# Attention and MoE on one core: a half-width third tile, third tiles turned only where an expert has one, and a last expert pass that ends tile by tile

**Profile.** How to read it: one execution, slowest core, us unless ns; L and a number is a source line. 1 busy time by engine, 2 the same in 40 slices (tenths; PEclk the granted TensorE clock), 3 DMA queues, 4 the chain that set the end, 5 groups by cost and what they waited for, 6 DMA issues and landing times.

```text
span 397.0 us, 8382 instructions
## 1 busy us (share of the span) xinstructions
PE 378.6 (95%) x2990; PEld 327.4 (82%) x2990; DVE 252.9 (64%) x796; ACT 202.7 (51%) x535; POOL 144.4 (36%) x192
## 2 busy tenths in 40 slices
PE   7899999998999999999999999999999999999990
PEld 7688777887877778889998989899999899999970
DVE  6787787799898555967665545556768674441120
ACT  2978788886877425536634415434646444411100
POOL 7549989835743432042250121024051340020002
PEclk9999999999999999999999999999999999999997
DMA  9998999999720121887666356354777673010001
GB/s 167 205 305 208 236 225 233 272 260 211 151 85 34 49 45 52 270 260 245 195 226 201 114 181 223 115 187 147 234 254 227 201 223 132 2 54 17 2 2 70
DMA packets 81314, 64.71 MB, mean 163 GB/s; under 512 B 63982, under 2 KB 63982, under 8 KB 81264
## 3 DMA queue, kind: packets, MB, share of 16 engines
q1 hardware_dynamic: 73600, 52.19, 48.2%
q0 software_dynamic: 3840, 11.03, 8.6%
q10 hardware_dynamic: 3824, 0.80, 1.2%
HBM read 54.56 MB, written 11.02 MB: 165 GB/s over the span
## 4 chain that ended last, share of the span: by engine, by line
PE 76%; POOL 10%; DVE 6%; issue 2%; DMA 2%; ACT 1%; SPq 1%; POOLq 0%; DVEq 0%
PE ps L1472 57%; PE ps L1330 4%; POOL weights_sb L617 4%; PE ps L1303 4%; PE ps L1341 3%; PE ps L1465 3%; PE ps L1269 2%; DMA q_rows<-in_q 2%; POOL probsT L624 2%; PE ps L1311 2%; POOL v_step L605 2%; POOL weights_sb L616 2%; DVE ps L905 1%; DVE probs L918 1%; POOL out L694 1%
## 5 line engine op out<-in xcount | busy, mean ns | idle before, releaser
L1472 PE MATMUL ps<-rowsT_hi,weights_sb 128*128 128x256 f32 (+1 forms) x512 | 120.7, 313 | 0.7 <-DVE rowsT_lo L1156 0.7
L1472 PE MATMUL ps<-weights_sb,hiddenT 128*128 128x512 f32 x480 | 118.3, 392 | 0.8 <-DVE hiddenT L1173 0.8
L1472 PEld LDWEIGHTS ps<-weights_sb,hiddenT 128*128 128x128 f32 x480 | 88.1, 188 | 17.3 <-DVE hiddenT L1173 1.0
L855 ACT ACTIVATE hiddenT<-ps 128x384 fp32r<-128x384 f32 (+1 forms) x64 | 30.6, 479 | 117.3 <-PE ps L1472 110.7
L1472 PEld LDWEIGHTS ps<-rowsT_hi,weights_sb 128*128 128x128 f32 x512 | 87.6, 188 | 2.2 <-DVE rowsT_lo L1156 1.1
L1181 DVE TENSOR_TENSOR weights_sb<-raw,weights_sb 128x1024 fp32r<-128x1024 f32 x56 | 68.5, 1223 | 18.1 <-ACT weights_sb L843 15.2
L1472 PE MATMUL ps<-rowsT_lo,weights_sb 128*128 128x256 f32 (+1 forms) x256 | 79.0, 309 | 0.0
L1173 DVE SCALAR_TENSOR_TENSOR hiddenT<-ps,hiddenT 128x384 fp32r<-128x384 f32 (+1 forms) x64 | 34.5, 539 | 62.1 <-ACT hiddenT L855 62.1
L843 ACT ACTIVATE weights_sb<-raw 128x1024 fp32r<-128x1024 f32 x56 | 58.9, 1052 | 0.2 <-DMA raw<-in_moe_w 0.2
L680 POOL DMA_INDIRECT gathered<-x_rows,src_row x21 | 21.7, 1035 | 95.5 <-DVE weight_now L1167 90.9
L694 POOL DMA_INDIRECT out<-y_sb,dst_row x21 | 24.4, 1161 | 86.9 <-DVE y_sb L1187 82.6
(11 more groups left out here) (173 smaller groups left out, 494.2 us busy)
## 6 DMA issues: line engine op xcount, KB each, us to landing
raw<-in_moe_w SPq DMA_DIRECT2D x64, 512.0 KB, 4.4
q_rows<-in_q SPq DMA_DIRECT2D x16, 256.0 KB, 5.9
v_rows<-in_v SPq DMA_DIRECT2D x16, 256.0 KB, 5.2
x_rows<-x_sb SPq DMA_DIRECT2D x16, 256.0 KB, 4.5
k_rows<-in_k SPq DMA_DIRECT2D x14, 256.0 KB, 6.3
k_rows<-in_k ACTq DMA_DIRECT2D x2, 256.0 KB, 6.7
v_rows<-in_v SPq DMA_DIRECT2D x4, 128.0 KB, 5.9
v_front<-in_v SPq DMA_DIRECT2D x4, 128.0 KB, 6.4
```

Of the source, the lines that this page charges most:

```text
L855: nc.scalar.activation(hiddenT[0][c % RINGED][:, 0:P * size], hiddenT_ps(c, size), ACT.Relu).then_inc(hiddenT_hi, 1)
L1472: ins = te.matmul(dst, left[a], right[c], start=first and n == 0, stop=last and n == 2)
```

**Starting point.**

- median of 3 runs: 398.88 us (398.73 to 399.06)
- the profiled execution: 398.74 us, span 397.0 us
- mean granted TensorE clock: 0.993 of full speed
- PE busy: 378.6 us (95%), 2990 matmuls
- DVE / ACT / POOL busy: 252.9 / 202.7 / 144.4 us
- first layer, matmuls with the rows' high part (L1472): 512, of 256 or 384 columns
- second layer (L1472, 512 columns): 480, mean 392 ns
- tile transposes of the passes (L1465): 92, in turns of 4
- last results: three products on DVE (L1187), one after another: from 385.18 us, 2.07 us together
- first two scatters issued on POOL for them (L694): at 386.72 and 388.01 us

**Reference program.**

```python
def _moe_ref(x, w_gate, w1, w2, capacity):          # x: 2304 x 512
    expert_idx = np.argmax(x @ w_gate, axis=1)
    ...                                             # gate_w; each expert's tokens into disp, up to capacity (576)
    h = np.maximum(np.einsum('ecd,edf->ecf', disp, w1), 0.0)   # 512 -> 1024
    y = np.einsum('ecf,efd->ecd', h, w2)                       # 1024 -> 512
    for i in range(N):
        if keep[i]:
            out[i] = gate_w[i] * y[expert_idx[i], pos[i]]
```

**Change tried.** Pass by pass, the third tile's size is now one of three: none (up to 256 tokens), half (257 to 320) and whole. In the half case the first layer has 320 columns; ScalarE, VectorE and the second layer work on 384 columns and three tiles as ever. A third tile without tokens is not transposed; the semaphores of the turns are now one per tile. The last pass runs the second layer for chunks 5 to 7 tile by tile. In pass 0 the second tile is transposed one chunk of the first tile's second layer earlier, right behind the first; the table work is cut in two, of which the small part is done after chunk 2 of pass 0 and the rest after chunk 2 of pass 1. The size of the next pass's third tile is read at the start of each pass, that of pass 1 at the start of pass 0.

```diff
-            vec.tensor_scalar(third_i[:, :], tiles_of[:, :], float(SIDE), None, ALU.is_ge).then_inc(sizes_ready, 1)
+            counts = late_ranks_ps[:, E * FULL:E * FULL + E]
+            link(vec.tensor_scalar(extra[:, :], counts, float(P * (SIDE - 1)), None, ALU.is_gt))
+            vec.scalar_tensor_tensor(out=third_i[:, :], in0=counts, scalar=float(P * (SIDE - 1) + HALF),
+                                     in1=extra[:, :], op0=ALU.is_gt, op1=ALU.add).then_inc(sizes_ready, 1)
...
                 for c in range(FC):
                     lower(n, c)
-                    if n == 0 and c == 0:
+                    if n == 0 and c == 2:
+                        make_targets()
+                    if n == 1 and c == 2:
                         make_tables()
...
-                last.then_inc(rows_turned, 1)
+                last.then_inc(rows_turned[i], 1)
...
-            def first_layer(n, size, c):
+            def first_layer(n, tokens, c):
                 for d in range(DC):
-                    last = product(hiddenT_ps(c, size), [weights(parity(n), kind, F * d + P * c, P) for kind in (0, 1)],
-                                   [part[:, d, 0:P * size] for part in rowsT[parity(n)]], d == 0, d == DC - 1)
+                    last = product(hiddenT_ps(c, tokens), [weights(parity(n), kind, F * d + P * c, P) for kind in (0, 1)],
+                                   [part[:, d, 0:tokens] for part in rowsT[parity(n)]], d == 0, d == DC - 1)
...
+            def last_chunks(n, size):
+
+                for i in range(size):
+                    for c in range(FC - RINGED, FC):
+                        if i == 0:
+                            pe.wait_ge(hiddenT_ready, n * FC + c + 1)
+                        last = product(y_ps(i), [part[c % RINGED][:, P * i:P * i + P] for part in hiddenT],
+                                       [weights(parity(n), kind, D * c, D) for kind in (2, 3)], False, c == FC - 1)
+                    last.then_inc(y_done[i], 1)
+
-            def step(n, size, c):
+            def step(n, size, c, spared=0):
                 if c < FC:
-                    first_layer(n, size, c)
-                if c >= RINGED - 1:
+                    first_layer(n, P * size - spared, c)
+                by_tiles = isinstance(n, int) and n == E - 1
+                if by_tiles and c == FC + RINGED - 2:
+                    last_chunks(n, size)
+                elif RINGED - 1 <= c < (FC - 1 if by_tiles else FC + RINGED - 1):
                     second_layer(n, size, c - (RINGED - 1))
...
+            def turn_third(n, third):
+
+                with pe.If(third > 0):
+                    turn_rows(n, SIDE - 1)
+                with pe.If(third < 1):
+                    pe.wait_ge(rowsT_ready, tile_count(n, 0))
+                    pe.sem_inc(rows_turned[SIDE - 1], 1)
...
             def group(n, third):
+                after = third_of(n + 1) if n + 1 < E else None
                 for c in range(FC + RINGED - 1):
                     if third is None:
                         step(n, SIDE - 1, c)
                     else:
-                        with pe.If(third > 0):
+                        with pe.If(third > 1):
                             step(n, SIDE, c)
+                        with pe.If(third < 2):
+                            with pe.If(third > 0):
+                                step(n, SIDE, c, HALF)
                         with pe.If(third < 1):
                             step(n, SIDE - 1, c)
...
-                    if c in TURNED_AT and n + 1 < E:
+                    if c in TURNED_AT[:-1] and n + 1 < E:
                         turn_rows(n + 1, c - TURNED_AT[0])
+                    if c == TURNED_AT[-1] and n + 1 < E:
+                        turn_third(n + 1, after)
+                return after
...
             turn_rows(0, 0)
-            first_second_layer(range(FC - 2, FC - 1))
             pe.wait_ge(filled_ready, 1)
             turn_rows(0, 1)
-            first_second_layer(range(FC - 1, FC)).then_inc(first_y_done, 1)
+            first_second_layer(range(FC - 2, FC)).then_inc(first_y_done, 1)
             rows_and_weights(0)
-            group(0, None)
+            pe.wait_ge(sizes_ready, 1)
+            third = group(0, None)
             pe.wait_ge(first_y_ready, 1)
-            pe.wait_ge(sizes_ready, 1)
             for n in range(1, E):
-                third = pe.value_load(third_i[0:1, n:n + 1], min_val=0, max_val=1)
                 rows_and_weights(n)
-                group(n, third)
+                third = group(n, third)
```

More of the change, by code:

```diff
@@ L120, in attention_moe @@
         first_y_ps = ps[:, 5, :]
-        hiddenT_ps = lambda c, size: ps[:, c % RINGED, 0:P * size]
+        hiddenT_ps = lambda c, tokens: ps[:, c % RINGED, 0:tokens]
         y_ps = lambda i: ps[:, RINGED + i, :]
@@ L337, in attention_moe @@
         is_full_ready = sem("is_full_ready")
-        rows_turned = sem("rows_turned")
+        rows_turned = [sem(f"rows_turned{i}") for i in range(SIDE)]
         rowsT_hi = sem("rowsT_hi")
@@ L669, in gather @@
                 if not (isinstance(n, int) and n == 0):
-                    pool.wait_ge(rows_turned, tiles_before(n))
+                    for i in range(sides(n)):
+                        if not (isinstance(n, int) and n == 1 and i == SIDE - 1):
+                            pool.wait_ge(rows_turned[i], n if i < SIDE - 1 else n - 1)
                     pool.wait_ge(weight_kept, n)
@@ L846, in rows_hi @@
             def rows_hi(n, i):
-                act.wait_ge(rows_turned, tile_count(n, i))
+                act.wait_ge(rows_turned[i], n + 1 if i < SIDE - 1 else n)
                 nc.scalar.activation(rowsT[parity(n)][0][:, :, P * i:P * i + P],
@@ L854, in relu @@
                 act.wait_ge(hidden_done, n * FC + c + 1)
-                nc.scalar.activation(hiddenT[0][c % RINGED][:, 0:P * size], hiddenT_ps(c, size),
+                nc.scalar.activation(hiddenT[0][c % RINGED][:, 0:P * size], hiddenT_ps(c, P * size),
                                      ACT.Relu).then_inc(hiddenT_hi, 1)
@@ L1166, in keep_weights @@
                     own = bass.ds(column, sides(n))
+                if sides(n) == SIDE:
+                    dve.wait_ge(gather_done[SIDE - 1], 16 * n)
                 vec.tensor_tensor(weight_now[:, parity(n), 0:sides(n)], gathered[:, 0:sides(n), D], kept[:, own],
@@ L1172, in lower @@
                 dve.wait_ge(hiddenT_hi, n * FC + c + 1)
-                vec.scalar_tensor_tensor(out=hiddenT[1][c % RINGED][:, 0:P * size], in0=hiddenT_ps(c, size), scalar=0.0,
+                vec.scalar_tensor_tensor(out=hiddenT[1][c % RINGED][:, 0:P * size], in0=hiddenT_ps(c, P * size), scalar=0.0,
                                          in1=hiddenT[0][c % RINGED][:, 0:P * size].bitcast(F32),
@@ L1216, in _, with make_targets @@
             vec.tensor_scalar(first_y[:, :], first_y_ps, first_weight[:, 0:1], None, ALU.mult).then_inc(first_y_ready, 1)
-            def make_tables():
+            def make_targets():
                 link(vec.scalar_tensor_tensor(out=is_free[:, :], in0=is_free[:, :], scalar=float(2 * N),
@@ L1220, in make_tables @@
                 vec.tensor_copy(dst_row[:, :], is_free[:, :]).then_inc(dst_ready, 1)
+            def make_tables():
                 te = [P, TABLE, E]
@@ L1505, in rows_and_weights, with third_of @@
                 pe.wait_ge(w_split[0], n * CHUNKS + CHUNKS)
+            def turn_third(n, third):
[4 more added lines that the diff above has]
+                    pe.sem_inc(rows_turned[SIDE - 1], 1)
+            def third_of(n):
+                return pe.value_load(third_i[0:1, n:n + 1], min_val=0, max_val=2)
             def group(n, third):
+                after = third_of(n + 1) if n + 1 < E else None
                 for c in range(FC + RINGED - 1):
```

**Forecast.** TensorE was taken to bound the expert passes, so work removed there shortens the span one for one. 2.8 + 1.2 + 0.9 + 0.3 + 1.1 - 0.2 = 6.1 us gave 392.8 us, range 391.8 to 394.6.

**After the run.** Run time went down by 1.3%.

The changed kernel took 394.02 us (median of 4 runs, 392.70 to 394.24) where the kernel before took 398.97 us beside it: ratio 0.9869, 95% interval 0.9853 to 0.9886. The forecast was 392.8 us. Measured again twice, it took 393.25 and 392.78 us; over all 13 runs the median is 393.24 us, 5.6 us less than the kernel before (398.8 us).

The account below looks back on a forecast made before the run.

Parts of the forecast that it names:

- the start of pass 0: Ahead of pass 0, of the 0.71 us idle the earlier second-tile turn gives back perhaps 0.3 us, size's read included.
- the half tile: Expert 3's first layer: 96 matmuls at 320 instead of 384 columns, 0.029 us less each, 2.8 us gained.
- the turns: Third-tile turns of experts 1, 4 and 5, 0.45 us each, are skipped: 1.2 us gained.
- the tables: In pass 0 the 0.81 us wait for a hidden chunk goes away, 0.9 us with the slowed matmul start behind it.
- the end: At the scatters the last result no longer queues behind two others, issued at 388.1 instead of 389.30 us: 1.1 us gained.
- The branches: One more nested branch at each step, over another copy of the code, charged at 0.2 us.
- the strongest counter case: Jumps over two large copies unhidden, 0.15 us at 70 steps of passes 1 to 7: 10.5 us, 403.3 us; slower 0.04.

**Why the prediction was right, and where it was off.**

The main cause of the gain is less work on TensorE in the expert passes, which it bounds: 96 first-layer matmuls of expert 3 with 320 instead of 384 columns and three transposed tiles less. Put back one at a time, they cost 2.64 and 1.41 us, together 4.05 of the 6.1 us by which the profiled spans differ. The forecast of 392.8 us, a gain of 6.1 us, held in direction and within its range; the measured medians were 394.02, 393.25 and 392.78 us, against 398.8 us before.

That the forecast sum of 6.1 us is also the difference of the profiled spans to the tenth is luck in part: the start of pass 0 came out 0.5 us worse than forecast and the half tile 0.16 us, the turns, the tables and the end came out 0.15 to 0.2 us better each, and the 0.2 us charged for branches did not appear. These errors cancel to within 0.1 us.

- **The half tile** was sized at 2.8 us from the pitch of the matmuls (0.175 us at 384 columns, 0.117 at 256, interpolated for 320). With whole third tiles instead, pass 3 took 34.27 us in place of 31.63: 2.64 us. The 0.52 us read for three matmuls is 0.173 us each and not 0.175; with that the same working gives 2.7 us.
- **The skipped turns** were sized at 1.2 us. With all turns made the three passes were 0.46, 0.44 and 0.51 us longer, 1.41 us together.
- **The tables**: 0.9 us was forecast for the wait that they had caused in pass 0. Pass 0 became 1.51 us shorter, of which 0.46 is a turn, so it was 1.05 us by subtraction; put back into the changed kernel the tables cost 0.84 us. In pass 1 they fitted: its length stayed at 23.91 us.
- **The end**: 1.1 us was forecast because the last scatter no longer queues behind two others. Its own times, 389.30 before and 388.1 us after, give 1.2 us. From the start of the third result on VectorE to the start of its scatter it was 2.79 us before and 1.54 after, 1.25 us less; with the old order of the last pass put back it was 2.79 us again, and the stretch from pass 0 to the end of the span 1.2 us longer.
- **The branches**: 0.2 us was charged for one more branch at each step, and the strongest counter case was 10.5 us for jumps that are no longer hidden. Pass 2 took 33.77 us before and 33.79 after, pass 1 23.91 both times. No price can be seen. The Trainium skill, "Runtime: NRT & Kernel Launch", section Instruction fetch mechanics, says that a jump stalls if its target lies outside the two pages of instructions on hand; a skipped copy of a step is some 40 matmuls and weight loads here, two in a row where the kernel before skipped one, and the trace shows no such stall, which is consistent with it. No run here tried a longer jump.
- **The start of pass 0 is the step that failed.** The forecast had 0.3 us gained from turning the second tile one chunk earlier, the read of the next size included. It was a loss of 0.2 to 0.3 us. The earlier turn does give 0.53 us (1.11 us from the last matmul of the first tile to the first of the pass with the turn in its old place, 0.58 in the new one). But the read of the size, to which the forecast gave no price of its own, now stands between the wait for the rows and the first matmul, and costs about 0.84 us: from the rows' end to the first matmul it is 0.88 to 0.90 us with it and 0.05 to 0.06 us without, and the distance from the last matmul of the first tile is 1.33 to 1.43 us. With the read moved ahead of the wait that distance was 0.58 us, so it is the read and not the longer code. The trace has the read itself too: an operation of 0.49 us on TensorE's sequencer that begins when the rows are ready, and two shorter ones behind it that end just before the first matmul.
- **The rest of the distance** between 392.8 and 394.02 us is no more than the scatter of executions: of 13 executions of the changed kernel three, all of the first session, took 393.9 to 394.2 us and the other ten 392.65 to 393.4, a spread of 1.6 us; the kernel before spread by as much (398.24 to 399.83). Why those three were long is not known. From the last matmul of the first tile to the end its three profiles agree within 0.1 us (239.2 to 239.3); the part ahead of it, attention and routing, varies by 0.5 us with the arrival of the first rows of q and k. Why the spans of the profiles differ by 6.1 us and the medians by 5.6 us is not settled beyond that.

The failed step pointed to a better version. The early read alone let TensorE catch up with the gathered rows of the next pass (pass 0 took 23.41 instead of 22.95 us). With these gathers issued before the scatter of the first tile as well, pass 0 was back at 22.98 us and the kernel took 392.18 and 392.11 us in two sessions, the second beside the changed kernel at 392.78, ratio to the kernel before 0.9832 (0.9816 to 0.9849) and 0.9836 (0.982 to 0.9852).

**What to carry to other kernels.**

Where one engine stands without gaps, count what leaves it and multiply by the distance of the starts: the two such terms, the half tile and the turns, came within 0.25 us each. Put the read of a value that steers branches ahead of a wait which it can overlap, not behind it. The summary of waits does not name it, since it puts the idle time down to the last semaphore; compare the end of the engine named with the start of the one that waited, and look at the source line of the read. After every wait that is taken away look for the next supplier, here a gather behind a scatter in one queue.

**What the runs showed of the hardware.**

- A read of one number from on-chip memory into a register of TensorE's instruction stream cost about 0.84 us when it stood between a wait and the first matmul, with nothing queued behind which it could hide (seven profiles). At the starts of the later passes it cost nothing that can be seen: the array has no idle time there, before or after the change, and pass 7, which has lost its read, kept its 34.69 us. The read's own operation was longest the first time, 485 ns in the changed kernel and 483 ns in the kernel before, where it was hidden; the others took about 0.3 us. The seven reads of the changed kernel:

```profile
L1540 PEldq TENSOR_LOAD <-third_i x7: 297/308/485, 152.2 to 311.0; - x7
```

- Branches around copies of some 40 matmuls and weight loads, three at each step instead of two, left the length of a pass alone (33.77 and 33.79 us for pass 2).
- A matmul with 320 columns stood 0.147 us from the next, between 0.117 for 256 and 0.175 for 384: this width, no multiple of 128, cost by its columns.
